# Turning v's first two tiles on VectorE, with k's loads and the first weight chunk rearranged

**Profile.** One profiled execution on the slowest core, in us unless ns is written; L12 is line 12 of the kernel. 1 busy time (PEld: TensorE's weight loads), 2 busy tenths in 40 slices (PEclk: granted clock), 3 DMA queues, 4 the chain that ended last, 5 costly groups with the idle time before them and its releaser, 6 DMA issues.

```text
span 2067.7 us, 26196 instructions
## 1 busy us (share of the span) xinstructions
PE 2060.5 (100%) x9304; PEld 1724.0 (83%) x9304; DVE 1604.5 (78%) x2452; ACT 1196.7 (58%) x2067; POOL 1.7 (0%) x8
## 2 busy tenths in 40 slices
PE   9999999999999999999999999999999999999999
PEld 8888888888888888888888888888888888888887
DVE  6898887877889777777797877777777777777776
ACT  5766666555566555555566655555555555555554
POOL 0000000000000000000000000000000000000000
PEclk9999999999999999999999999999999999999999
DMA  9402032110211101101112011011011010110111
GB/s 335 111 11 72 31 82 57 43 36 6 58 44 21 41 1 42 31 10 36 46 31 81 6 36 41 1 42 40 0 42 39 2 41 13 29 41 1 40 21 20
DMA packets 224275, 86.90 MB, mean 42 GB/s; under 512 B 193520, under 2 KB 213488, under 8 KB 221584
## 3 DMA queue, kind: packets, MB, share of 16 engines
q1 hardware_dynamic: 219744, 84.21, 15.7%
q10 hardware_dynamic: 4400, 1.02, 0.3%
HBM read 60.29 MB, written 24.90 MB: 41 GB/s over the span
## 4 chain that ended last, share of the span: by engine, by line
PE 96%; DVE 2%; ACT 1%; issue 0%; DMA 0%; SPq 0%; DVEq 0%; ACTq 0%
PE bank L424 16%; PE bank L423 16%; PE bank L425 16%; PE bank L413 14%; PE bank L414 14%; PE bank L415 14%; PE bank L625 2%; DVE gl L947 0%; DVE g_sb L974 0%; PE bank L576 0%; PE bank L540 0%; PE bank L520 0%; PE bank L518 0%; PE bank L516 0%; DMA qk<-in_k 0%
## 5 line engine op out<-in xcount | busy, mean ns | idle before, releaser
L423 PE MATMUL bank<-gh,oh 128*128 128x512 f32 (+1 forms) x1534 | 594.3, 387 | 0.0
L424 PE MATMUL bank<-gl,oh 128*128 128x512 f32 (+1 forms) x1534 | 594.1, 387 | 0.0
L425 PE MATMUL bank<-gh,ol 128*128 128x512 f32 (+1 forms) x1534 | 594.1, 387 | 0.0
L413 PE MATMUL bank<-xh,wsh 128*128 128x512 f32 (+1 forms) x1344 | 523.5, 389 | 0.4 <-ACT p_sb L684 0.3
L414 PE MATMUL bank<-xl,wsh 128*128 128x512 f32 (+1 forms) x1344 | 520.8, 387 | 0.0
L415 PE MATMUL bank<-xh,wsl 128*128 128x512 f32 (+1 forms) x1344 | 520.6, 387 | 0.0
L947 DVE TENSOR_TENSOR gl<-g_sb,gh 128x512 fp32r<-128x512 f32 (+1 forms) x767 | 491.4, 679 | 1.1 <-ACT gh L684 1.0
L684 ACT ACTIVATE gh<-g_sb 128x512 fp32r<-128x512 f32 (+1 forms) x767 | 460.7, 620 | 28.6 <-DVE g_sb L974 28.0
L684 ACT ACTIVATE p_sb<-bank 128x512 f32<-128x512 f32 (+1 forms) x384 | 227.5, 592 | 330.2 <-PE bank L415 329.9
L974 DVE SCALAR_TENSOR_TENSOR g_sb<-g_sb 128x512 f32<-128x512 f32 (+1 forms) x576 | 395.2, 686 | 18.9
L423 PEld LDWEIGHTS bank<-gh,oh 128*128 128x128 f32 x1534 | 287.9, 188 | 58.6 <-DVE gl L947 1.1
(11 more groups left out here) (119 smaller groups left out, 949.8 us busy)
## 6 DMA issues: line engine op xcount, KB each, us to landing
y_mid<-xf SPq DMA_DIRECT2D x10, 1024.0 KB, 3.9
xf<-y_mid SPq DMA_DIRECT2D x10, 1024.0 KB, 5.3
out<-xf SPq DMA_DIRECT2D x160, 64.0 KB, 2.0
v_sb<-in_v SPq DMA_DIRECT2D x72, 128.0 KB, 3.1
qk<-in_q SPq DMA_DIRECT2D x12, 512.0 KB, 5.5
qk<-in_k SPq DMA_DIRECT2D x12, 512.0 KB, 6.4
w_raw<-in_moe_w_in SPq DMA_DIRECT2D x32, 128.0 KB, 3.9
o_raw<-in_moe_w_out SPq DMA_DIRECT2D x16, 256.0 KB, 5.3
```

What stands on the lines that cost most here:

```text
L413: nc.tensor.matmul(ps[:, 0:n], wsh[:, c, cols], ah, start=first, stop=False, skip_group_check=not first)
L423: nc.tensor.matmul(ps, oh[:, half, c, cols], hi, start=first, stop=False)
L424: nc.tensor.matmul(ps, oh[:, half, c, cols], lo, start=False, stop=False)
L425: return nc.tensor.matmul(ps, ol[:, half, c, cols], hi, start=False, stop=last)
```

**Timings so far.**

| | before |
|---|---|
| median of 3 runs | 2069.57 us (2069.55 to 2069.6) |
| the profiled execution's own time | 2069.47 us |
| its span in the profile | 2067.7 us |
| TensorE matmuls busy | 2060.5 us (100%) |
| VectorE busy | 1604.5 us (78%) |
| ScalarE busy | 1196.7 us (58%) |
| mean transfer rate | 42 GB/s over the span, 335 GB/s in the first 52 us |
| busy share of the 16 DMA engines | 0.90 from 23 to 30 us, 0.88 from 30 to 37 us |

**Reference program.**

```python
def _attn_ref(q, k, v, tau):                      # q, k, v: (2, 6080, 256) f32
    qn = q / (np.linalg.norm(q, axis=1, keepdims=True) + 1e-06)
    kn = k / (np.linalg.norm(k, axis=1, keepdims=True) + 1e-06)
    s = kn.transpose(0, 2, 1) @ qn / tau          # (2, 256, 256)
    s = s - s.max(-1, keepdims=True)
    a = np.exp(s)
    a /= a.sum(-1, keepdims=True) + 1e-09
    return (v @ a).astype(np.float32)

def _moe_ref(x, w_in, w_out):                     # x: (12160, 256), d_ff 2048; applied twice
    h = x @ w_in
    r = np.maximum(h, 0.0)
    return (r * r @ w_out).astype(np.float32)
```

**Patch.** v's first two tiles are loaded in 32x32 blocks, right after the loads of q and k tiles 6 and 8, and VectorE turns them between add_halves and copy_norm2; TensorE's transposes and ScalarE's copies of them go. ScalarE's queue issues k's tiles 1 to 3. The first weight chunk is split into high and low in two steps, the first two of its seven blocks ahead of the combining operations; the first two products wait for those two blocks only. The early logits are dealt out anew.

```diff
--- before.py
+++ after.py
@@ -44,6 +44,7 @@
     W_AHEAD = 5
     EARLY = 4
     WARM = 6
+    TURN_AT = (6, 8)
 
     def wait(engine, semaphore, value):
         if value > 0:
@@ -157,7 +158,7 @@
 
         bank = [ctx.enter_context(nc.psum_tensor(f"bank{n}", [P, 512], f32)) for n in range(8)]
         ps_a, ps_b, ps_c, ps_t = bank[0], bank[1], bank[2], bank[7]
-        ps_e, ps_v = bank[6], bank[2:6]
+        ps_e = bank[6]
         y_ps = {(d, t): bank[3 + 2 * t + d] for d in range(2) for t in range(2)}
 
 
@@ -178,9 +179,10 @@
         fold_hi, fold_lo = sem("fold_hi"), sem("fold_lo")
         e_loaded = [sem(f"e_loaded{n}") for n in range(EARLY)]
         e_used, e_sq, e_summed, e_kept = sem("e_used"), sem("e_sq"), sem("e_summed"), sem("e_kept")
-        v_first_loaded, v_turned = sem("v_first_loaded"), sem("v_turned")
+        v_first_loaded = sem("v_first_loaded")
         w_loaded = [sem(f"w_loaded{n}") for n in range(QUADS)]
         o_loaded = [sem(f"o_loaded{n}") for n in range(QUADS)]
+        first_hi, first_lo = sem("first_hi"), sem("first_lo")
         w2_loaded, s_ready, w_hi, w_lo = sem("w2_loaded"), sem("s_ready"), sem("w_hi"), sem("w_lo")
         o_hi, o_lo = sem("o_hi"), sem("o_lo")
         v_loaded, x_tiles, y_loaded = sem("v_loaded"), sem("x_tiles"), sem("y_loaded")
@@ -260,16 +262,21 @@
                 engine.dma_start(slot[:, n, cols], tiled(x, 0)[0][:, cols]).then_inc(first_loaded[piece], 16)
             engine.dma_start(slot[:, n, HALF:2 * HALF], tiled(x, 0)[0][:, HALF:2 * HALF]).then_inc(qk_loaded[0], 16)
 
+        def load_next_k(engine):
+            for g in range(1, QS):
+                engine.dma_start(qk[g][:, 1, :], tiled(k, 0)[g]).then_inc(qk_loaded[g], 16)
+
         @block.sync
         def _(sp):
             def load_qk(g):
                 slot = qk[g % QS]
                 wait(sp, qk_used, g - QS + 1)
                 wait(sp, qk_sq, g - QS + 1)
+                if g == 0:
+                    load_first(sp, 0)
                 for n, x in enumerate((q, k)):
-                    if g == 0:
-                        if n == 0:
-                            load_first(sp, n)
+                    if g == 0 or (g < QS and n == 1):
+                        continue
                     elif g < FULL:
                         sp.dma_start(slot[:, n, :], tiled(x, 0)[g]).then_inc(qk_loaded[g % QS], 16)
                     else:
@@ -281,6 +288,12 @@
                     sp.wait_ge(qk_sq, slot_of[e] + 1)
                 for n, x in enumerate((q, k)):
                     sp.dma_start(slots[e][:, n, :], tiled(x, 1)[e]).then_inc(e_loaded[e], 16)
+
+            def load_first_v(t):
+                for a, src in both(v, 0, t):
+                    dst = packed((v_sb, v_first)[t], TILE)[a * SQ32:(a + 1) * SQ32]\
+                        .rearrange("p d (n c) -> p d n c", c=SQ32)
+                    sp.dma_start(dst, src).then_inc((v_loaded, v_first_loaded)[t], 16)
 
             def load_v(u, t):
                 wait(sp, x_tiles, 2 * u + t)
@@ -344,11 +357,9 @@
             sp.dma_start(tau_sb, tau.partition_broadcast(P)).then_inc(tau_loaded, 16)
             for g in range(2, TILES):
                 load_qk(g)
+                if g in TURN_AT:
+                    load_first_v(TURN_AT.index(g))
             load_early(0)
-            for t in range(2):
-                src = v[0, t * TILE:(t + 1) * TILE, :].rearrange("(j p) c -> p j c", p=P)
-                dst = (v_sb, v_first)[t].rearrange("p d n -> p (d n)").rearrange("p (j c) -> p j c", c=C)
-                sp.dma_start(dst, src).then_inc((v_loaded, v_first_loaded)[t], 16)
             load_w(0)
             load_early(1)
             load_w(1)
@@ -431,7 +442,9 @@
                     pe.wait_ge(logits_ready, CB)
                 if c == 0:
                     pe.wait_ge(x_lo, len(PIECES) * u + 1)
-                if u % PAIRS == 0 and u <= LAYER:
+                if Q == 0:
+                    pe.wait_ge(first_lo, 1)
+                elif u % PAIRS == 0 and u <= LAYER:
                     pe.wait_ge(w_lo, (u // PAIRS) * QUADS + c + 1)
                 product(0, ps_a, Q, True).then_inc(p1_done, 1)
 
@@ -441,6 +454,8 @@
 
             def p6(Q):
                 pe.wait_ge(p1_copied, Q + 1)
+                if Q == 0:
+                    pe.wait_ge(w_lo, 1)
                 if Q % QUADS == 0:
                     pe.wait_ge(x_lo, len(PIECES) * (Q // QUADS) + 2)
                 product(5, ps_a, Q, False).then_inc(p6_done, 1)
@@ -520,15 +535,6 @@
                         mm = nc.tensor.matmul(ps, lo[0:np_, 1, k_cols], hi[0:np_, 0, q_cols], start=False,
                                               stop=m == RAWS - 1 and j == 1, skip_group_check=True)
                 mm.then_inc(raw_used, 1)
-
-            def turn_first(t):
-                pe.wait_ge((v_loaded, v_first_loaded)[t], 16)
-                rows = (v_sb, v_first)[t].rearrange("p d n -> p (d n)").rearrange("p (j c) -> p j c", c=C)
-                for cb in range(CB):
-                    for j in range(J):
-                        mm = nc.tensor.transpose(ps_v[2 * t + cb][:, j * P:(j + 1) * P],
-                                                 rows[:, j, cb * P:(cb + 1) * P], ident[:, :])
-                    mm.then_inc(v_turned, 1)
 
             def early_logits(first, last):
 
@@ -627,17 +633,14 @@
                                               start=(g == 0 and j == 0), stop=(g == TILES - 1 and j == J - 1))
                 mm.then_inc(qk_used, 1)
             norms(0)
-            early_logits(0, 2)
-            turn_first(0)
+            early_logits(0, 3)
             q_inverse_row(0)
-            turn_first(1)
-            early_logits(2, 5)
+            early_logits(3, 7)
             transpose_probs(0)
-            early_logits(5, 6)
+            early_logits(7, 8)
             fold(0)
-            early_logits(6, 7)
+            early_logits(8, 10)
             fold(1)
-            early_logits(7, 10)
             for k in range(PERIODS):
                 dn = k > 0
                 p1(k)
@@ -793,13 +796,6 @@
                 act.wait_ge(e_used, EARLY)
                 copy(s_acc[:, :, :].rearrange("p a b -> p (a b)"), ps_e[:, :]).then_inc(e_kept, 1)
 
-            def take_first(t):
-
-                for cb, place in enumerate(((B11, B21), (B12, B22))[t]):
-                    act.wait_ge(v_turned, 2 * t + cb + 1)
-                    last = copy(xf[:, place, :], ps_v[2 * t + cb][:, :])
-                last.then_inc(x_tiles, 1)
-
             def take_fold(j):
                 act.wait_ge(sums_ready, j // QUADS + 1)
                 act.wait_ge(fold_ready, j + 1)
@@ -816,7 +812,12 @@
                     act.wait_ge(p3_done, (s * PAIRS - 1) * QUADS + c + 1)
                 elif c >= QUADS // 2:
                     act.wait_ge(e_summed, 2 * 3 - 1)
-                copy(wsh[:, c, :], wst[:, 0:M, :].rearrange("p m x -> p (m x)")).then_inc(w_hi, 1)
+                m = 2 if j == 0 else 0
+                copy(wsh[:, c, m * P:M * P], wst[:, m:M, :].rearrange("p m x -> p (m x)")).then_inc(w_hi, 1)
+
+            def split_first():
+                act.wait_ge(fold_taken, 1)
+                copy(wsh[:, 0, 0:2 * P], wst[:, 0:2, :].rearrange("p m x -> p (m x)")).then_inc(first_hi, 1)
 
             def split_o(j):
                 layer, c = divmod(j, QUADS)
@@ -868,6 +869,7 @@
                     exp(1)
 
             load_first(act, 1)
+            load_next_k(act)
             act.wait_ge(consts_set, 3)
             nc.scalar.activation(stats[:, 8:9], ones[:, 0:1], ACT.Sqrt).then_inc(warm, 1)
             for g in range(TILES):
@@ -882,13 +884,12 @@
             sqrt(0)
             act.wait_ge(warm, 1)
             nc.scalar.activation(stats[:, 8:9], ones[:, 0:1], ACT.Exp).then_inc(warm, 1)
-            take_first(0)
-            take_first(1)
             split_x(0, 0)
             exp(0)
             copy_probs(0)
             split_x(0, 1)
             take_fold(0)
+            split_first()
             split_x(0, 2)
             split_w(0)
             square_early(0)
@@ -982,10 +983,16 @@
 
             def transpose_x(u, t):
                 n = width(u)
-                dve.wait_ge(v_loaded, 16 + 64 * (2 * (u - 1) + t + 1))
+                dve.wait_ge(v_loaded, 64 + 64 * (2 * (u - 1) + t + 1))
                 wait(dve, y_stored, 16 * (u - 1))
                 for cb, place in enumerate(((B11, B21), (B12, B22))[t]):
                     last = nc.vector.transpose(xf[:, place, 0:n], packed(v_sb, n)[:, cb, :])
+                last.then_inc(x_tiles, 1)
+
+            def turn_first(t):
+                dve.wait_ge((v_loaded, v_first_loaded)[t], 64)
+                for cb, place in enumerate(((B11, B21), (B12, B22))[t]):
+                    last = nc.vector.transpose(xf[:, place, :], packed((v_sb, v_first)[t], TILE)[:, cb, :])
                 last.then_inc(x_tiles, 1)
 
             def subtract_t(u, which):
@@ -1030,7 +1037,14 @@
```

(11 more changed lines are left out.)

**Effect.** Change in run time: +0.27%.

The kernel after took 2074.7 us (median of 11 runs, 2073.65 to 2079.48) against 2069.52 us before (11 runs, 2069.32 to 2070.55): 5.18 us longer, a ratio of 1.0027 with a 95% interval of 1.0019 to 1.0036. It is slower, clear of the noise, and above the stated range of 2067.1 to 2070.9 us. The profiled execution took 2073.9 us, with a span of 2072.1 us against 2067.7 us, 4.4 us longer.

A forecast was written before the change was run, and what follows sets the result against it. TensorE, busy 2060.5 us of the span, was taken as the bound, so only the opening could move the end. Terms of -0.5 and +0.6 us came near zero; allowing for part of 1.74 us, -0.3 us gave 2069.3 us, range 2067.1 to 2070.9.

The forecast's parts named there:

- The step that failed: Loads of v's first two tiles among those of q and k: no stall expected, engines 0.90 and 0.88 busy.
- a way to the slower side: Opening: v's small blocks delay q and k, TensorE starves 5 us in the logits; 2074.5 us, chance 0.04 for slower.
- The four transposes on VectorE: Turning v on VectorE: 2.6 us of work falls into its 3.12 us wait for the norms, costing nothing.
- The 0.5 us for k's loads from ScalarE's queue: Opening: issuing k's next tiles from the other queue shortens TensorE's 0.71 us wait before the second tile by 0.5 us.
- The part on the first products: First products: the split chunk makes ScalarE's copy about 0.6 us later; TensorE arrives two microseconds sooner and waits.
- the 1.74 us taken off TensorE: Turning of v leaves TensorE's queue, two groups of some 0.87 us each; not on the path setting the first products.

**Why the prediction was wrong.**

- The main cause: v's first two tiles, 1 MB, were put ahead of the last tiles of q and k as 32x32 blocks, that is in pieces of 128 bytes, and these occupied the transfer engines for more than twice as long as the same bytes in rows: 6.6 us of all 16 engines (8192 pieces of 13.0 ns) against 3.1 us (1024 pieces of 1 KB at 48.6 ns). With the blocks alone put at that place in the kernel before, the time was 2073.73 us, 4.2 of the 5.2 us lost; with whole rows of 1 KB at the same place in the kernel after, 2071.46 us, so 3.2 us came back. (In both of these kernels the first unit's v is not in the reference's order; the engines do the same work on it.) The 1.0 us that the blocks alone don't make fits the two smaller costs below, 0.81 and 0.42 us, but wasn't measured by itself. In the two windows in which the blocks travelled the engines moved 103 and 152 GB/s; in the same windows with whole rows, 397 and 407 GB/s. The Trainium skill ("DMA: Bandwidth & Descriptors", Specifications) gives 512 bytes as the smallest transfer at line rate; the traces agree in direction, with those rates for 128 and for 1024 bytes. The rows also fill 128 partitions with each transfer and the blocks 32; no run tells the two apart.
- The step that failed was "v's blocks arrive while the DMA engines are 0.90 and 0.88 busy, and the loads run some tiles ahead, so I expect no stall there". The blocks were given no price, as if they fitted into the free share. That share was about 1.5 us (7 us at 0.10 and 7 us at 0.12), and the blocks took 6.6 us. The last tile landed at 45.65 us instead of 40.08 us, TensorE waited 1.46 us within the logits and 1.22 us for the sums of the squares, and the norms began 3.48 us late. The lead of the loads was also read at the wrong reader: the sums of the squares, not the logits, set the norms, and they had been only 2.14 us ahead.
- The forecast named a way to the slower side, with a chance of 0.04 for any slower end: v's blocks delay q and k, TensorE starves in the logits for 5 us, and the time is 2074.5 us. The mechanism took place, but most of it came through the squares; the waits in the logits were 1.46 us and not 5 us, so the closeness to the 2074.7 us measured is partly luck.
- The four transposes on VectorE were to cost nothing, as they would fall into its idle wait for the norms. That is right only while the squares run ahead. With the last tile late there was no idle stretch before the norms, and the transposes (1.30 and 1.26 us) came to stand in the chain: TensorE's row of the inverses followed the norms after 4.30 us, not 3.49 us, so 0.81 us.
- The 0.5 us for k's loads from ScalarE's queue didn't come: the second tile started at 9.39 us against 9.27 us. The transfer engines were already full from 4 to 9 us (share 1.01, 376 GB/s before; 1.03, 379 GB/s after), and the second queue didn't add to that.
- The part on the first products held. The forecast was that the copy of the first product on ScalarE comes 0.6 us later through the split chunk, and that TensorE, relieved of its transposes, waits there. Counted from the transposing of the probabilities that copy came 0.56 us later (11.46 instead of 10.90 us) and the next product into the same bank 0.42 us later, after a wait of 2.18 us for the copy. With rows and the chunk split in one step, the time was 2069.95 us, no faster than before (ratio 1.0002, 0.9992 to 1.0011): the 1.74 us taken off TensorE turned into waits for weights and for ScalarE (1.02 and 0.45 us).
- Not the main cause: SyncE being held for 6 to 7 us by the four issues of each tile of v. With the blocks issued by GpSimd, the tiles of q and k behind them were issued on time, and the kernel took 2074.49 us. The hold can have cost the 1.5 us for which the engines stood idle in the two windows, with the last tile 1.0 us sooner under GpSimd. One difference remains open there, since that queue builds its transfers in another way.

**What to carry to other kernels.**

A load that is moved into a stream which feeds the critical engine has to be priced in transfer time by its piece size, not by its bytes: 1 MB in 128-byte pieces took 6.6 us of all transfer engines, where 1 MB in rows of 1 KB took 3.1 us, and a busy share of 0.9 that looked like room left 1.5 us. Look for the last transfer of the stream, and for who waits for it besides the obvious reader: here the squares on ScalarE and VectorE, which were only 2.14 us ahead, carried most of the delay, and not the logits. Work taken off a busy engine shortens nothing if the next thing that it does already waits for another engine's chain, and an idle stretch that is to hide new work may vanish through the same change.

**What else the runs showed.**

A wait for transfers was also followed by a lower clock of TensorE. With the blocks alone in the kernel before, TensorE waited 2.21 us for q and k, and windows behind that wait (us; TensorE busy; granted clock; share of the transfer engines; GB/s) read:

```profile
41.00:43.00 2.00, 2.00 (x6) 0.50 1.05 285
43.00:45.00 2.00, 2.00 (x8) 0.73 1.02 264
45.00:47.00 2.00, 2.00 (x11) 1.00 0.98 342
```

The clock fell to the lower of its two levels (1.2 instead of 2.4 GHz) behind the wait and rose again while TensorE worked; the 48 matmul rows took 12.32 us instead of 10.63 us in the profiled execution of the kernel after, whose wait was 1.46 us and whose clock stayed at 1.00. It cost little there: the last sum of the squares ended at 51.13 us, and the norms began at 51.41 us. The clock may have a part in the wide spread of the kernel after: its run of 2079.48 us has a mean granted clock of 0.997, while its runs at 1.000 lie between 2073.65 and 2074.87 us. But its run of 2077.95 us has 0.999, as have runs of the kernel before that took 2069.5 us, so this isn't shown.
